# Delta-rule attention in groups: a triangular solve in 64-row blocks in place of 32-row blocks

## What was changed

For groups 1 to 5 the 32 x 32 inverses are joined into inverses of 64 x 64 blocks, by two products on TensorE (`cross` 0 and 1), and the solve has three steps in place of seven. The operands are laid out by two VectorE transposes of 128 x 1024 (`lay` 0 and 1) and by four ScalarE copies after the first (`spread_out`); GpSimd zeroes two quarters (`zero_td`). Group 0 keeps the seven steps.

```diff
@@ order
-        out.append(("inverse", g + 1, 0))
+        for n_lay in range(TURNS):
+            out.append(("lay", g + 1, n_lay))
+            mlp(2.6)
         out.append(("ks", g + 1, 0))
         mlp(2.6)
-        for s in range(STAGES):
+        out.append(("cross", g + 1, 0))
+        mlp(2.6)
+        out.append(("cross", g + 1, 1))
+        mlp(2.6)
+        for s in range(3):
             out.append(("solve", g + 1, s))
-            mlp(2.6 if s + 1 < STAGES else 2.0)
+            mlp(2.6 if s < 2 else 2.0)
+        if g == 0:
+            mlp(100.0, PAIR_PIECES + NF1)
@@ GpSimd, after invert
+            def zero_td(g):
+                pool.wait_ge(inv_step, INV * (g + 1))
+                for q in (0, 2):
+                    ins = pool.memset(td[q * BS:(q + 1) * BS, R:U, BS:HALF], 0.0)
+                ins.then_inc(td_zero, 1)
...
@@ ScalarE
+            def spread_out(g):
+                act.wait_ge(tdt_ready, laid_out(g, 1))
+                for q in (1, 3):
+                    blk = slice(q * BS, (q + 1) * BS)
+                    ins = act.copy(td[blk, :, BS:HALF], td[blk, :, 0:BS])
+                ins.then_inc(spread, 1)
+                act.wait_ge(spread, 2 * g - 1)
+                for q in (1, 3):
+                    blk = slice(q * BS, (q + 1) * BS)
+                    ins = act.copy(td[blk, 0:R, 0:BS], padrows[blk, 0:1].unsqueeze(2).broadcast_to([BS, R, BS]))
+                ins.then_inc(spread, 1)
+            def cross(g, n):
+                act.wait_ge(cross_mm, 2 * g - 1 + n)
+                if n == 0:
+                    act.activation(cross_sb.rearrange("p r i -> p (r i)"), att[:, 0, :], ACT.Copy, scale=-1.0).then_inc(cross_copied, 1)
+                else:
+                    for q in (1, 3):
+                        blk = slice(q * BS, (q + 1) * BS)
+                        ins = act.copy(td[blk, R:U, 0:BS], att[blk, 1, :].rearrange("p (r i) -> p r i", r=R))
+                    ins.then_inc(joined[1], 1)
@@ VectorE
+            def lay(g, n):
+                if n == 0:
+                    dve.wait_ge(inv_step, INV * (g + 1))
+                    dve.wait_ge(solve_mm, solved(g))
+                    dve.transpose(td[:, :, 0:BS].rearrange("p u i -> p i u"), x_sb.rearrange("p c i -> p i c")).then_inc(tdt_ready, 1)
+                else:
+                    for half in range(2):
+                        dve.wait_ge(xt_loaded[half], XT_DMAS * g)
+                    dve.transpose(tn.rearrange("p u c -> p c u"), x_sb).then_inc(tdt_ready, 1)
+            def cross(g, n):
+                if n == 1:
+                    dve.wait_ge(cross_mm, 2 * g)
+                    for q in (0, 2):
+                        blk = slice(q * BS, (q + 1) * BS)
+                        ins = dve.tensor_copy(td[blk, 0:R, BS:HALF], att[blk, 1, :].rearrange("p (r i) -> p r i", r=R))
+                    ins.then_inc(joined[0], 1)
@@ TensorE
+            def cross(g, n):
+                if n == 0:
+                    pe.wait_ge(spread, 2 * g - 1)
+                    pe.wait_ge(r_ready, 4 * g)
+                else:
+                    pe.wait_ge(tdt_ready, laid_out(g, TURNS))
+                    pe.wait_ge(cross_copied, g)
+                for r in range(R):
+                    for q in range(NB):
+                        u, other = q % 2 * R + r, q ^ 1
+                        blk, far = slice(q * BS, (q + 1) * BS), slice(other * BS, (other + 1) * BS)
+                        if n == 0:
+                            ins = pe.matmul(att[blk, 0, r * BS:(r + 1) * BS], mk[far, u, blk],
+                                            td[far, u, other % 2 * BS:(other % 2 + 1) * BS], start=True, stop=True)
+                        else:
+                            ins = pe.matmul(att[blk, 1, r * BS:(r + 1) * BS], tn[blk, u, :], cross_sb[blk, r, :], start=True, stop=True)
+                ins.then_inc(cross_mm, 1)
+            def solve(g, s):
+                k = (s + 1) // 2
+                for half in range(2):
...
+                    for r in range(half * RH, (half + 1) * RH):
+                        for a in range(2):
+                            blk, first = half_rows(a, k), half_rows(a, 0)
+                            res = att[blk, 2 * half + a, (r - half * RH) * D:(r - half * RH + 1) * D]
+                            if s % 2 == 0:
+                                ins = pe.matmul(res, td[blk, a * R + r, :], v_sb[blk, a, r, :], start=True, stop=True)
+                            else:
+                                ins = pe.matmul(res, mk[first, a * R + r, blk], v_sb[first, a, r, :], start=True, stop=True)
+                    ins.then_inc(solve_mm, 1)
```

More of the change, by code:

```diff
@@ L48, with solved, stored_w, updated_r @@
 STAGES = 2 * NB - 1
+HALF = P // 2
+TURNS = 2
+def solved(g):
+    return 0 if g == 0 else 2 * STAGES + 6 * (g - 1)
+def stored_w(g):
+    return 0 if g == 0 else 2 * NB + 4 * (g - 1)
+def updated_r(g):
+    return 0 if g == 0 else 4 * (NB - 1) + 4 * (g - 1)
+def laid_out(g, n):
+    return 1 if g == 0 else 1 + TURNS * (g - 1) + n
 HB = NF1 // 2
@@ L142, with half_rows @@
 ORDER = [order(g) for g in range(NG)]
+def half_rows(a, k):
+    lo = (k if a == 0 else 1 - k) * HALF
+    return slice(lo, lo + HALF)
 def block_rows(a, k):
@@ L159, in build @@
         slots = nc.dram_tensor("slots", [NE * REGION, ROW], F32, kind="Internal").ap()
-        sizes = dict(mk=U * P, mq=U * P, kt=R * P, qt=R * P, v=U * D, k=U * D, x=BS * BS, g=BS * BS, prod=BS * BS // 4, tdt=U * BS,
+        sizes = dict(mk=U * P, mq=U * P, kt=R * P, qt=R * P, v=U * D, k=U * D, x=BS * BS, prod=BS * BS // 4, tdt=U * BS, g=BS * BS,
                      state=R * P, yt=R * P)
@@ L174, in build @@
         tdt = views["tdt"].rearrange("p (u i) -> p u i", u=U)
+        td_at = sum(sizes[name] for name in list(sizes)[:list(sizes).index("tdt")])
+        td = arena[:, td_at:td_at + U * HALF].rearrange("p (u i) -> p u i", u=U)
+        tn = views["yt"][:, 0:U * BS].rearrange("p (u i) -> p u i", u=U)
+        cross_sb = views["yt"][:, U * BS:U * BS + R * BS].rearrange("p (r i) -> p r i", r=R)
         g_sb = views["g"].rearrange("p (i j) -> p i j", i=BS)
@@ L266, in build @@
         v_scaled = sem("v_scaled"); inv_step = sem("inv_step"); tdt_ready = sem("tdt_ready")
+        spread = sem("spread"); td_zero = sem("td_zero"); cross_mm = sem("cross_mm"); cross_copied = sem("cross_copied"); joined = [sem("joined0"), sem("joined1")]
         ks_mm = sem("ks_mm"); r_ready = sem("r_ready"); solve_mm = sem("solve_mm")
@@ L287, in clear_x @@
             if g >= 1:
-                eng.wait_ge(tdt_ready, g)
+                eng.wait_ge(tdt_ready, laid_out(g - 1, TURNS))
             if g >= TURNED:
@@ L480, in mix @@
                     pool.tensor_tensor(wb[:, res, :, :], wb[:, one, :, :], wb[:, two, :, :], op).then_inc(mixed, 1)
+            def zero_td(g):
[3 more added lines that the diff above has]
+                ins.then_inc(td_zero, 1)
+                pool.wait_ge(td_zero, g)
             def scale_v(g):
@@ L508, in _ @@
             invert(pool, 1)
+            zero_td(1)
             scale_v(1)
@@ L514, in _ @@
                         invert(pool, g + 2)
+                        zero_td(g + 2)
                         scale_v(g + 2)
@@ L561, in solve @@
                     k = s // 2
-                    blk = block_rows(1, k)
+                    blk = block_rows(1, k) if g == 0 else half_rows(1, k)
                     for half in range(2):
-                        act.wait_ge(solve_mm, 2 * STAGES * g + 2 * s + half + 1)
+                        act.wait_ge(solve_mm, solved(g) + 2 * s + half + 1)
                         act.copy(v_sb[blk, 1, half * RH:(half + 1) * RH, :].rearrange("p r d -> p (r d)"),
@@ L644, in _ @@
                         mlp(g, n)
+                    elif kind == "lay":
+                        if n == 0:
+                            spread_out(gg)
+                    elif kind == "cross":
+                        cross(gg, n)
                     elif kind == "solve":
@@ L718, in turn, with inverse_0 @@
                 dve.transpose(g_sb, kd.rearrange("p u j -> p j u")).then_inc(diag_ready, 1)
[L720 to L724, removed]
+            def inverse_0():
+                dve.wait_ge(inv_step, INV)
                 dve.transpose(tdt.rearrange("p u i -> p i u"), x_sb.rearrange("p c i -> p i c")).then_inc(tdt_ready, 1)
+            def lay(g, n):
[14 more added lines that the diff above has]
+                    ins.then_inc(joined[0], 1)
             def ks(g):
@@ L738, in solve @@
                 for half in range(2):
-                    dve.wait_ge(solve_mm, 2 * STAGES * g + 2 * s + half + 1)
+                    dve.wait_ge(solve_mm, solved(g) + 2 * s + half + 1)
                     for a in range(2):
-                        blk = block_rows(a, k)
+                        blk = block_rows(a, k) if g == 0 else half_rows(a, k)
                         ps = att[blk, 2 * half + a, 0:RH * D]
```

(46 more changed lines are left out.)

## What the kernel has to compute

```python
k_n = k / (norm(k) + 1e-6)                       # q, k, v: (4, 8, 768, 48), float32
for t in range(768):
    y[t] = q[t] @ state                          # state: 48 x 48 for each of 32 heads
    state += beta[t] * outer(k_n[t], v[t] - k_n[t] @ state)
x = y as (3072, 384)
x = leaky_relu(x @ w_in) @ w_out                 # 384 -> 2048 -> 384
e = argmax(x @ w_gate)                           # then 384 -> 1024 -> 384 by expert e, scaled by two gates
```

## Where the time went without the edit

| what | value |
|---|---|
| median of 3 runs | 1090.44 us (1089.63 to 1091.97) |
| profiled execution, its own time | 1092.03 us |
| its span in the trace | 1090.3 us |
| granted TensorE clock, mean share of full speed | 0.972 |
| TensorE busy (matmul) | 1030.6 us, 95% |
| VectorE busy | 479.4 us, 44% |
| ScalarE busy | 195.2 us, 18% |
| GpSimd busy | 314.1 us, 29% |
| chain that ended last | TensorE 79%, VectorE 11%, GpSimd 5%, issue 3% |

### One profiled run, no edit

How to read it: one execution, slowest core, us unless ns; L and a number is a source line. 1 busy time by engine, 2 the same in 40 slices (tenths; PEclk the granted TensorE clock), 3 DMA queues, 4 the chain that set the end, 5 groups by cost and what they waited for, 6 DMA issues and landing times.

```text
span 1090.3 us, 23868 instructions
## 1 busy us (share of the span) xinstructions
PE 1030.6 (95%) x10105; PEld 898.7 (82%) x10105; DVE 479.4 (44%) x1035; ACT 195.2 (18%) x371; POOL 314.1 (29%) x424
## 2 busy tenths in 40 slices
PE   6678998999999999999999999999799999999996
PEld 5457887989989799989998999998578787878784
DVE  6749565375475638383648433645111111111110
ACT  4211111211321233121412111111010101010100
POOL 1319820860078106820484000100321110101010
PEclk8689898999999999999999999999999999999998
DMA  6763210520500241022200054003246231011110
GB/s 133 184 183 70 59 31 2 117 49 13 107 12 1 61 84 35 1 61 37 54 1 31 3 195 182 31 1 131 99 166 227 85 130 37 29 37 37 37 37 11
DMA packets 68056, 76.38 MB, mean 70 GB/s; under 512 B 23183, under 2 KB 55665, under 8 KB 67936
## 3 DMA queue, kind: packets, MB, share of 16 engines
q1 hardware_dynamic: 60592, 51.01, 18.8%
q0 software_dynamic: 6912, 23.89, 6.0%
q10 hardware_dynamic: 464, 0.20, 0.1%
HBM read 58.78 MB, written 12.09 MB: 65 GB/s over the span
## 4 chain that ended last, share of the span: by engine, by line
PE 79%; DVE 11%; POOL 5%; issue 3%; DMA 0%; ACT 0%; SPq 0%; POOLq 0%; DVEq 0%
PE x2p L1113 19%; PE hp L1086 16%; PE x2p L1225 13%; PE hp L1235 13%; PE att L1039 3%; PE att L1030 3%; PE att L973 2%; PE att L1055 2%; PE att L1050 2%; POOL arena L309 2%; POOL arena L305 2%; DVE late L776 2%; DVE arena L309 1%; DVE arena L305 1%; PE hp L1208 1%
## 5 line engine op out<-in xcount | busy, mean ns | idle before, releaser
L1086 PE MATMUL hp<-xt,win 128*128 128x256 f32 x1152 | 262.3, 386 | 2.5 <-DMA xt<-arena 2.5
L1086 PEld LDWEIGHTS hp<-xt,win 128*128 128x128 f32 x1152 | 218.9, 192 | 32.8 <-issue 2.6
L1113 PE MATMUL x2p<-wb,late 128*128 128x200 f32 x1344 | 238.5, 336 | 6.2 <-DVE late L776 6.1
L1113 PEld LDWEIGHTS x2p<-wb,late 128*128 128x128 f32 x1344 | 227.0, 190 | 10.9 <-DVE late L776 8.5
L1225 PEld LDWEIGHTS x2p<-arena 128*128 128x128 f32 x1152 | 132.3, 192 | 6.9 <-ACT arena L662 0.8
L1225 PE MATMUL x2p<-arena 128*128 128x128 f32 x1152 | 132.6, 275 | 0.6 <-ACT arena L662 0.6
L1235 PE MATMUL hp<-arena 128*128 128x384 f32 x384 | 127.8, 486 | 0.0
L582 ACT COPY late<-hp 128x512 f32<-128x512 f32 x96 | 56.2, 585 | 326.0 <-PE hp L1086 326.0
L776 DVE SCALAR_TENSOR_TENSOR late<-late 128x512 f32<-128x512 f32 x96 | 79.5, 828 | 69.4 <-ACT late L582 69.0
L1235 PEld LDWEIGHTS hp<-arena 128*128 128x128 f32 x384 | 71.1, 190 | 44.5
L538 POOL DMA_INDIRECT out<-arena,token x28 | 28.0, 1001 | 262.8 <-DVE arena L942 247.1
(11 more groups left out here) (158 smaller groups left out, 955.3 us busy)
## 6 DMA issues: line engine op xcount, KB each, us to landing
arena<-in_w SPq DMA_DIRECT2D x6, 1536.0 KB, 15.1
arena<-in_w POOLq DMA_DIRECT2D x6, 1536.0 KB, 9.1
arena<-slots SPq DMA_DIRECT2D x29, 201.0 KB, 2.4
arena<-in_qt SPq DMA_DIRECT2D x12, 384.0 KB, 6.0
xt<-arena SPq DMA_DIRECT2D x69, 48.0 KB, 2.0
late<-in_w_out_t SPq DMA_DIRECT2D x6, 512.0 KB, 4.3
win<-in_w_in SPq DMA_DIRECT2D x6, 512.0 KB, 4.1
win<-in_w SPq DMA_DIRECT2D x2, 1536.0 KB, 8.4
```

What stands on the lines that cost most here:

```text
L1086: ins = pe.matmul(hp[:, m % 2, j * PAIR_T:(j + 1) * PAIR_T], win[:, k, f * P:(f + 1) * P], xt[:, (2 * g + pair) % 3, k, :], start=(k == 0) ...
L1113: ins = pe.matmul(x2p[:, (NPR * pr + i) % 2, 0:HALF_N], held, wb[:, i, m, :], start=(m == 0), stop=(m == HB - 1))
```

## Expected

TensorE was taken to bound the kernel where the change acts: 26 us saved in five groups, less 12.5 us back in waits, net 13.5 us off, giving 1077 us, range 1064 to 1088.

## On the chip

Run time went up by 2.4%.

The kernel became slower: 1116.81 us, the median of 4 runs (1114.96 to 1121.55), against 1090.9 us before in 4 runs. The ratio is 1.0243, with a 95% interval from 1.0208 to 1.0277. The forecast was 1077 us.

The account below looks back on a forecast made before the run.

Parts of the forecast that it names:

- That TensorE bounds this part, and that a saving there counts: From group 1's first solve to group 5's last, a TensorE microsecond saved is worth one if the next engine is ready.
- The saving: Solve in groups 1 to 5: 12.1 us of steps replaced by 6.8 us, 5.2 us less a group, 26 us in five.
- the price of a joining product: Each of two new TensorE products a group: 128 instructions at 9.4 ns each, 1.2 us a product.
- What comes back: Before each group's first joining product: a wait of 1 to 4.5 us, taken as 2.5 us a group, 12.5 us back.
- way to slower: ScalarE, stopped at the spreading, starves the dense layer's two result banks: 8 us wait a group, 1104 us; slower given 0.12.

## Review

### Why the prediction was wrong

**The main cause.** ScalarE got a wait in the middle of its list. It has to spread the laid-out inverses (four copies) before it copies the next dense-layer results out of the two banks, and it stood there until VectorE's transpose had landed, 6.2 us in group 4, and then copied for 3.4 us. TensorE's next dense-layer product needed one of the banks that stood full behind it: 21.5 us of waits in four groups (2.6, 7.5, 5.7 and 5.7 us). Behind each wait TensorE ran at the lower clock for a while. With the spreading moved one slot later in ScalarE's list and nothing else, the kernel took 1084.9 us in place of 1116.8 us, and that wait shrank to 1.5 us.

**That TensorE bounds this part, and that a saving there counts: right in part.** With the spreading moved, the five groups took 514.5 us, against 524.5 us before and 546.3 us in the changed kernel. So 10.0 us of TensorE's own saving (18.5 us, next paragraph) arrived once the wait was gone. Of the 8.5 us that didn't, 4.7 us went to the wait for the subtractions, which the prediction did name: 9.3 us then, against 4.6 us in the kernel before.

**The saving: too large.** The prediction took 5.2 us a group, with three solve steps at the 1.48 us of the old ones. A joining product came out as forecast where nothing held it (1.21 us for 1.2), but a step on 64 x 64 blocks takes 2.00 us with the same number of instructions and columns. The saving is 3.7 us a group, 18.5 us in five. In group 1 TensorE also stood idle for 2.1 us around the two joining products, for no reason that the profile shows. The row that gave the price of a joining product, 193 small matmuls in 1.81 us, was followed by 2.49 us of the same idle time, and the prediction left that out.

**What comes back: the step that failed.** The prediction said 2.5 us a group, 12.5 us in all, and placed it in front of the first joining product, as a wait for the subtractions. That wait was 5.0 us in all, about as long as the one before the old first solve (4.6 us). The loss sat elsewhere, in front of the dense layer's next piece, which was the prediction's own way to slower: ScalarE starving the two banks. It was written down with 8 us a group, given 0.12, and left out of the sum, where the trace of the kernel before could have priced it. In group 4 of the kernel before, TensorE reached the place where the new order puts the layouts at 467.66 us (the row is the product that feeds the subtractions):

```profile
467.66 3.71 PE L1005 MATMUL att<-arena 112*128 112x96 f32 x32
```

VectorE began its transpose only at 471.17 us, to end at 473.3 us. The new order has dense-layer pieces of 1.4 us at that place. A piece fills half a bank, and one bank is half full by then, so the two banks leave room for three: TensorE runs dry at about 471.9 us. ScalarE is through with two copies of 1.0 us, two of half the length and the first bank at about 476.9 us. That is an estimate of 5 us of waiting, and 5.7 us were measured. In groups 1 and 2 the room is four pieces, and group 1, with no routing ahead, had no wait.

**The clock: missing from the sum.** The slowed matmuls behind the waits cost about 19 us, counted from their lengths against the same instructions at the full level: 4.3, 6.4, 6.8 and 1.5 us in groups 2 to 5. The granted clock was 1.00 ahead of group 3's wait and a mean of 0.60 in the 15 us behind it. When that wait and those of groups 4 and 5 were filled with matmuls nobody reads, the kernel took 1105.2 us with 15.1 us more work on TensorE, and group 3's clock stayed at 1.00. So 21.5 us of waiting and 19 us of slow matmuls stand against 18.5 us saved, 22 us net, where the five groups lost 21.8 us. That the two agree so closely is partly luck. The sum leaves out the 4.6 us of waits for the subtractions and about 2 us of slow matmuls that groups 2 to 5 of the kernel before had of their own. It also leaves out group 1, which was to gain 3.7 us and lost 1.9: 2.5 us of it is a wait for the subtractions, 2.1 us the idle time named above. The 8 us a group of the way to slower is luck of the same kind: waits and slow matmuls together make 40 us in five groups, but the waits alone only about half of that.

**What it was not.** VectorE's second transpose ahead of the subtractions was the strongest rival. With that transpose moved behind them alone, the kernel still took 1110.4 us, 6.4 us less than the changed kernel, and the wait for ScalarE's copy was the same 21.5 us; with both moves it took 1085.4 us, as with ScalarE's alone.

The Trainium skill, in "TensorE: Matmul & The Clock Gate", under "Architectural detail: the array is 16× 32×32, not 1× 128×128", says that ScalarE and VectorE take their instructions strictly in order. The trace agrees: ScalarE stood 6.22 us at the spreading while a full bank waited for its next instruction. The Trainium skill, on the same page under "HAM oscillation — how this bites in real kernels", describes a TensorE that waits for transfers between stretches of matmuls and comes out of every wait at the half clock. This case's windows agree for waits on ScalarE, with a mean of 0.60 and 0.58 in the 15 us behind waits of 7.5 and 5.7 us; behind group 5's 5.7 us it was 0.50 for the first 2.8 us and 0.99 after that.

**Left open.** Why the lower clock lasted 3 us behind one wait of 5.7 us and most of 15 us behind another is not shown, nor what the idle time around group 1's joining products is. Some 4 us of the difference lie outside the five groups: 1.5 us ahead of group 1, and 2.5 us at the end, where the run with the spreading moved also has 2.2 us. No run isolated them.

### What to carry to other kernels

An engine that serves the bottleneck in order must not be given a wait on a third engine ahead of work that the bottleneck needs soon: write down how far the bottleneck can run on without it (here three or four pieces of 1.4 us, by two banks), and when the third engine really comes, which is read from the trace and not from the list. Place such work behind the services that are due first; here the move of one line was worth 31.9 us. Price a wait of TensorE as its length plus the matmuls at half speed behind it, which here cost nearly as much again in all, but from 1.5 to 6.8 us behind single waits of the same 5.7 us.

### What the runs showed of the hardware

- Matmuls of 32 columns that cycle through four separate 32-blocks of the array went by at 9.5 ns each (128 in 1.21 us), while steps of 48 columns on two 64 x 64 blocks took 31 ns each (64 in 2.00 us) against 23 ns on 32 x 32 blocks (64 in 1.48 us). The old subtractions from 64 rows into 32 took 23 ns as well (64 in 1.48 us), so the extra 8 ns came with the second 32 output rows, not with the longer sum.
- Work whose result nobody reads made the kernel faster: 15.1 us of matmuls put into TensorE's waits took 11.6 us off the time. The clock stayed at its full level in group 3 (1.00), and in group 4 it was 0.86 over the 25 us around the wait, with another wait in them.
- ScalarE's copy of 32 partitions with 1024 elements took 1.04 us, as long as its copy of 112 partitions with 1024 elements (1.01 us): a layout done by quarters of the partitions paid the full price for each quarter.
